# KK from keys laid with the halves exchanged, interleaved with KQ on four quarters of the array

**Profiler page.** How to read it: one execution, slowest core, us unless ns; L and a number is a source line. 1 busy time by engine, 2 the same in 40 slices (tenths; PEclk the granted TensorE clock), 3 DMA queues, 4 the chain that set the end, 5 groups by cost and what they waited for, 6 DMA issues and landing times.

```text
span 1089.8 us, 27301 instructions
## 1 busy us (share of the span) xinstructions
PE 974.7 (89%) x10964; PEld 841.9 (77%) x10965; DVE 508.5 (47%) x1098; ACT 298.1 (27%) x552; POOL 323.7 (30%) x589
## 2 busy tenths in 40 slices
PE   2264999999999998999999999999946999999995
PEld 2253787888788887888888788888845999999995
DVE  3865665466545654556445553333374222222221
ACT  2022232233322332323323223222310222222221
POOL 1112134333243332433333334332311122222221
PEclk8656999999999999999999999999975999999998
DMA  8594357755675576655765565443537611172110
GB/s 237 163 217 156 93 175 214 222 162 179 180 204 172 180 211 177 207 173 167 212 167 169 157 180 164 151 153 114 167 105 257 217 44 43 37 240 69 43 43 23
DMA packets 151160, 170.10 MB, mean 156 GB/s; under 512 B 109567, under 2 KB 115841, under 8 KB 151056
## 3 DMA queue, kind: packets, MB, share of 16 engines
q0 software_dynamic: 32800, 114.65, 32.1%
q1 hardware_dynamic: 118256, 53.94, 19.7%
HBM read 99.34 MB, written 69.40 MB: 155 GB/s over the span
## 4 chain that ended last, share of the span: by engine, by line
PE 80%; DVE 8%; DMA 6%; issue 2%; ACT 1%; POOL 1%; SPq 0%; DVEq 0%; POOLq 0%; ACTq 0%
PE bank L487 20%; PE bank L489 18%; PE bank L488 18%; PE bank L533 3%; PE bank L415 2%; PE bank L447 2%; PE bank L663 2%; PE bank L403 2%; PE bank L457 2%; PE bank L433 2%; DVE work L960 2%; PE bank L477 2%; PE bank L467 2%; DMA work<-we_in 2%; DVE work L964 1%
## 5 line engine op out<-in xcount | busy, mean ns | idle before, releaser
L487 PE MATMUL bank<-wbuf,x_hi 128*128 128x512 f32 (+1 forms) x582 | 247.9, 426 | 3.5 <-DVE x_lo L1287 1.3
L489 PE MATMUL bank<-wbuf,x_lo 128*128 128x512 f32 (+1 forms) x582 | 230.6, 396 | 0.0
L488 PE MATMUL bank<-wbuf,x_hi 128*128 128x512 f32 (+1 forms) x582 | 230.4, 396 | 0.0
L718 ACT ACTIVATE work<-bank 128x512 f32<-128x512 f32 (+1 forms) x193 | 105.1, 545 | 348.3 <-PE bank L489 198.9
L1356 POOL DMA_DIRECT2D expert_split_scratch<-work x128 | 70.3, 549 | 428.3 <-DVE work L1008 416.2
L487 PE MATMUL bank<-wbuf,g_hi 128*128 128x384 f32 (+1 forms) x488 | 173.1, 355 | 5.3 <-DVE g_lo L1297 2.6
L489 PE MATMUL bank<-wbuf,g_lo 128*128 128x384 f32 (+1 forms) x488 | 164.9, 338 | 0.0
L488 PE MATMUL bank<-wbuf,g_hi 128*128 128x384 f32 (+1 forms) x488 | 164.6, 337 | 0.0
L1008 DVE TENSOR_TENSOR work<-work 128x384 fp32r<-128x384 f32 x128 | 70.9, 554 | 144.6 <-ACT work L718 144.6
L487 PEld LDWEIGHTS bank<-wbuf,x_hi 128*128 128x128 f32 x582 | 111.0, 191 | 28.3 <-issue 2.9
L489 PEld LDWEIGHTS bank<-wbuf,x_lo 128*128 128x128 f32 x582 | 110.7, 190 | 26.0
(11 more groups left out here) (143 smaller groups left out, 1242.7 us busy)
## 6 DMA issues: line engine op xcount, KB each, us to landing
expert_split_scratch<-work POOLq DMA_DIRECT2D x256, 192.0 KB, 2.7
work<-we_in POOLq DMA_DIRECT2D x128, 192.0 KB, 3.4
work<-a_in POOLq DMA_DIRECT2D x24, 896.0 KB, 6.9
wbuf<-expert_split_scratch SPq DMA_DIRECT2D x24, 768.0 KB, 6.2
work<-wm_in POOLq DMA_DIRECT2D x18, 384.0 KB, 4.9
inverse_in_scratch<-work SPq DMA_DIRECT2D x24, 256.0 KB, 2.9
work<-a_in SPq DMA_DIRECT2D x6, 768.0 KB, 6.2
x_scratch<-work SPq DMA_DIRECT2D x48, 96.0 KB, 2.5
```

The lines of the kernel that those rows point to most:

```text
L487: pe.matmul(o, a_hi, w_hi, start=first, stop=False)
L488: pe.matmul(o, a_hi, w_lo, start=False, stop=False)
L489: return pe.matmul(o, a_lo, w_hi, start=False, stop=last)
L718: return act.activation(o, i, ACT.Copy)
```

**Old kernel.**

- time, median of 3: 1093.02 us
- profiled execution, its own time: 1091.77 us
- its span: 1089.8 us
- TensorE matmul busy: 974.7 us (89%)
- VectorE busy: 508.5 us (47%)
- ScalarE busy: 298.1 us (27%)
- GpSimd busy: 323.7 us (30%)
- share of TensorE in the chain that ended last: 80%
- share of VectorE in it: 8%
- mean granted clock: 0.94

**Reference program.**

```python
# delta-rule attention: B, H, S, D = 4, 8, 768, 48
k_n = k / (norm(k) + 1e-6)
for t in range(S):
    y[t] = q[t] @ state
    v_old = state^T @ k_n[t]
    state += beta[t] * outer(k_n[t], v[t] - v_old)
x = y as (3072, 384)
x = ((x @ w_a) * (x @ w_b)) @ w_out           # dense, width 1536
# top-1 of 8 experts per token, width 1024
out = gate * (relu(x @ w1[e]) @ w2[e])
```

**Change tried.** The keys for KK come from a new input that holds the same keys with the two partition halves exchanged. KK's product for output half h then reads its operands from the other half: with h = 0 rows 64 to 111 give output partitions 0 to 63, and with h = 64 rows 0 to 47 give partitions 64 to 127. KQ reads and writes the same half, as before. KQ of step n + 1 and KK of step n + 8 go out as one group, unit by unit two of KQ and two of KK, at KK's old place; KQ's old place, ahead of `b_products(t, 2)`, is empty. On VectorE `kq_mask(n + 1)` moves from behind the first `g_split` of the slot to behind the second. The first eight KK, ahead of slot 0, stay groups of their own, with keys in exchanged halves.

```diff
-                sp.dma_start(dst, a_in[:, n:n + 2, 0:KQ_W]).then_inc(s_kt[n // 2 % 2], 16)
+                sp.dma_start(dst, kt_in[:, n:n + 2, :]).then_inc(s_kt[n // 2 % 2], 16)
...
-                sp.dma_start(a_kt[:, n % 2, :], a_in[:, n, 0:KQ_W]).then_inc(s_kt[n % 2], 16)
+                sp.dma_start(a_kt[:, n % 2, :], kt_in[:, n, :]).then_inc(s_kt[n % 2], 16)
...
+            def kk_product(n, u, h):
+                k = kt_of(n)[CH - h:CH - h + HD, u * CH:(u + 1) * CH]
+                return pe.matmul(kk_bank(n)[h:h + CH, u * CH:(u + 1) * CH], k, k, start=True, stop=True)
...
+            def kq_product(n, u, h):
                 row = a_row[:, n % 2, :]
+                return pe.matmul(bank[0][h:h + CH, u * CH:(u + 1) * CH], row[h:h + HD, u * CH:(u + 1) * CH],
+                                 row[h:h + HD, KQ_W + u * CH:KQ_W + (u + 1) * CH], start=True, stop=True)
...
+            def kq_and_kk(n, m):
+                kq_waits(n)
+                kk_waits(m)
+                for u in range(U):
+                    for h in HALF:
+                        kq = kq_product(n, u, h)
+                    for h in HALF:
+                        kk = kk_product(m, u, h)
+                kq.then_inc(S["kqmm"], 1)
+                kk.then_inc(S["kk"], 1)
...
                     a_products(t, 2)
-                if n + 1 < STEPS:
-                    kq_products(n + 1)
                 if b:
                     b_products(t, 2)
                     g_transposes(t, 1)
                     out_products(t, 0)
                 if n + AHEAD < STEPS:
-                    kk_products(n + AHEAD)
+                    kq_and_kk(n + 1, n + AHEAD)
+                elif n + 1 < STEPS:
+                    kq_products(n + 1)
...
                     g_split(t, 0)
-                if a1:
-                    kq_mask(n + 1)
                 lo_piece(n, 3)
                 sub_part(n, MIDDLE)
...
                     g_split(t, 1)
+                if a1:
+                    kq_mask(n + 1)
                 sub_part(n, NEXT)
...
+        "kt_in": np.ascontiguousarray(np.roll(by_feature(k), CH, axis=0)),
```

More of the change, by code:

```diff
@@ L68, in constant_table, with build @@
     return t
-def build(nc, a_in, beta_in, wm_in, we_in, wg_in, mb_in, mid_in, const_in, out):
+def build(nc, a_in, kt_in, beta_in, wm_in, we_in, wg_in, mb_in, mid_in, const_in, out):
     x2 = nc.dram_tensor("x2_scratch", [N, D], F32).ap()
@@ L390, in _, with kk_waits @@
             HALF = (0, CH)
-            def kk_products(n):
+            def kk_waits(n):
                 if n < 8:
@@ L398, in kk_products, with kq_waits @@
                     pe.wait_ge(S["at"], 2 if n == 6 else 3 if n == 7 else n)
-                kt, o = kt_of(n), kk_bank(n)
+            def kk_product(n, u, h):
+                k = kt_of(n)[CH - h:CH - h + HD, u * CH:(u + 1) * CH]
+                return pe.matmul(kk_bank(n)[h:h + CH, u * CH:(u + 1) * CH], k, k, start=True, stop=True)
+            def kk_products(n):
+                kk_waits(n)
                 for u in range(U):
                     for h in HALF:
-                        k = kt[h:h + HD, u * CH:(u + 1) * CH]
-                        mm = pe.matmul(o[h:h + CH, u * CH:(u + 1) * CH], k, k, start=True, stop=True)
+                        mm = kk_product(n, u, h)
                 mm.then_inc(S["kk"], 1)
-            def kq_products(n):
+            def kq_waits(n):
                 pe.wait_ge(s_row[n % 2], 16 * (n // 2 + 1))
@@ L411, in kq_products @@
                     pe.wait_ge(S["kqm"], n)
+            def kq_product(n, u, h):
                 row = a_row[:, n % 2, :]
+                return pe.matmul(bank[0][h:h + CH, u * CH:(u + 1) * CH], row[h:h + HD, u * CH:(u + 1) * CH],
+                                 row[h:h + HD, KQ_W + u * CH:KQ_W + (u + 1) * CH], start=True, stop=True)
+            def kq_products(n):
+                kq_waits(n)
                 for u in range(U):
                     for h in HALF:
-                        mm = pe.matmul(bank[0][h:h + CH, u * CH:(u + 1) * CH],
-                                       row[h:h + HD, u * CH:(u + 1) * CH],
-                                       row[h:h + HD, KQ_W + u * CH:KQ_W + (u + 1) * CH], start=True, stop=True)
+                        mm = kq_product(n, u, h)
                 mm.then_inc(S["kqmm"], 1)
+            def kq_and_kk(n, m):
+                kq_waits(n)
+                kk_waits(m)
[6 more added lines that the diff above has]
+                kk.then_inc(S["kk"], 1)
             def r_and_qs(n):
```

**Outcome.** Run time went down by 1.4%.

The changed kernel takes 1078.34 us (median of 4 runs, 1077.49 to 1080.28) against 1093.71 us for the kernel before (median of 4 runs, one more than stood above): ratio 0.9861, 95% interval 0.9842 to 0.988. It is 1.4% faster, by about 15 us.

What follows compares the result with a forecast made beforehand. The prediction took TensorE to bound the slots where the change acts: 1093 us, less 16 for the combined group, plus 8 for stalls (9, 1 more behind, less 2 of existing waits), gives 1085 us, range 1078 to 1092.

Steps and rivals of the forecast that it cites:

- TensorE is what bounds the slots: Slots of 29.25 us: TensorE has almost no idle time (longest wait under 2 us), so less TensorE work shortens the slot.
- The gain per slot: KQ and KK on TensorE: 1.2 us combined instead of two slices of 1.17, 1.1 us less in 15 slots, 16 us.
- The stalls: TensorE before the x transposes: late mask delays the third g split, 1.4 us in the slot shown, 9 over slots 2-15.
- Slots 1 to 15 net: 16 us less from the combined group in 15 slots, against 9 us of stalls over slots 2 to 15.
- Behind slot 15: Stalls behind slots 2 to 15: 1 us more, less 2 us of waits that the kernel before already has.
- The sum: Whole kernel: 1093 - 16 + 8 = 1085 us; chance of faster by over 0.5% 0.62.
- The way to the other side: Combined group on TensorE: a common weight-loading path makes 64 records take both groups' time; only stalls stay, 1101 us; slower 0.06.

**Why the prediction was right, and where its terms were off.**

The main cause is that KQ and KK now work on all four quarters of the array at once. With the keys back in the same halves, and all else as in the change, their group took 2.01 us instead of 1.10, and the kernel 1090.27 us against 1091.9 for the kernel before timed beside it (ratio 0.9989, where the change has 0.9861). The full gain needs both parts of the change. Exchanged halves with two separate groups gave 1090.62 us (ratio 0.9986), with each group at its old 1.08 us from start to next start. Exchanged halves in one place, but KQ's products first and KK's behind them, gave a group of 1.84 us and 1084.0 us (ratio 0.9934). The Trainium skill, page "TensorEngine Tiling (Array Packing)", Key Properties, states that tiles operate independently, so that different ones can load weights and multiply in parallel; the alternating group agrees (64 records in 1.10 us), and the ordered one shows that the products must also stand next to each other. On the order, the Trainium skill, page "TensorE: Matmul & The Clock Gate", section "The mechanism" (under "What overlaps and what doesn't"), says that matmuls start and end in program order. The ordered group's 1.84 us agrees in the main; at its seam the trace has a few records of KK that start before the last ones of KQ.

Point by point (a slot is the stretch of TensorE's list that belongs to one step; a stall is the time by which the x transposes, near its end, come late because VectorE's third g split is not done):

- **TensorE is what bounds the slots.** Right. A slot without a new wait went from 29.23 to 27.94 us, all of it out of TensorE's work.
- **The gain per slot.** The prediction took 1.2 us for the combined group in place of two slices of 1.17, which is 1.1 us a slot and 16 us in all. The mechanism was right and the size low: the group took 1.10, and a slot without a stall is 1.29 us shorter (29.23 - 27.94). Of these the two groups of 1.08 give 1.06 us, and the rest is the 0.2 us that the dense products lost at each interruption by KQ. Over 15 slots that is 19.3 us.
- **The stalls.** The prediction was that the mask, waiting on VectorE for the combined group, pushes the inverse's NEXT steps, at_form and the third g split behind it, so that TensorE waits ahead of the x transposes: 1.4 us in slot 14, 9 us in slots 2 to 15. Measured: 1.33 us in slot 14, 10.3 in slots 2 to 15 (10.65 with slot 1). The pattern held too: 0.8 to 1.3 us in most slots, 0.3 in slots 1 and 13, none in slots 3, 11 and 15, where no NEXT steps stand; slot 7, of the same kind, had 0.76, there because ScalarE waited 4.14 us for the load of the sixth expert piece and VectorE 0.83 us for ScalarE. With the mask moved behind the x split, the stalls of slots 1 to 15 fell to 3.5 us, so the cause that was forecast is the main one. The kernel hardly gained by it (1075.78 us, ratio 0.9866): slots 1 to 15 won 4.5 of the 7.2 us, and slots 16 to 22 lost 1.9.
- **Slots 1 to 15 net.** Forecast were 16 less 9, 7 us. Measured, 19.3 less 10.65 is 8.7 us, and the traces differ by 8.7 there.
- **Behind slot 15.** The prediction had 1 us of further stalls there, less 2 us of waits that the kernel before already has, but counted as if they stood in slots 2 to 15. They stood in slots 16 to 21: 3.0 us before, 1.8 after. Those slots took 1.8 us less after the change. Three kernels with KQ and its mask in their new places had 198.0, 199.1 and 199.2 us for slots 16 to 22, and the two with both in their old places 198.8 and 199.8; so no effect of the new place can be told from the spread.
- **The start.** The prediction had no term for the new input. The first keys landed about 2 us earlier in all five kernels that load it (first product at 9.26 to 9.54 us against 11.32), and slot 1 began at 71.4 to 72.5 us against 73.74. That would put the start's share at 1 to 2 us, but it is not shown: it rests on one trace of the kernel before, and the kernel with the new input and the exchange alone has a ratio of 0.9986 (0.9967 to 1.0004), which can't be told from no gain.
- **The sum.** 8 us were forecast net and 15 measured, 13.5 in the spans. Those 13.5 are the 8 forecast, 3.3 more from the group and the dense products, 1.7 less for the larger stalls in slots 1 to 15, 0.8 more in slots 16 to 22 (1.8 against a net 1), 1.7 up to slot 1, and 1.3 in slot 23 and the experts, where the code is the same in both and the six traces lie between 339.2 and 341.6 us. So 8.7 of the 13.5 us are traced to the fused groups and their stalls, and the rest stays open. So the gain was nearly twice the forecast, and the time lies inside the range by 0.3 us only. The last three of these terms were not foreseen and nearly carried the time out of the range; that it stayed inside is in part luck.
- **The way to the other side**, that loading weights for every record is a common path and 64 records take as long as the two groups did, did not come: with 64 columns four quarters ran at the same pace for each quarter as two (64 records in 1.10 us, 32 in 1.08).

**What to carry to other kernels.**

Small products on two quarters of the array leave half of it free. A second group of products that is independent of the first could use it here at almost no cost in time (1.10 us for both, 1.08 for one), with its operands in the other partition half and its instructions alternating with the first group's. The other half alone, with the groups apart, brought nothing that could be measured, and without the alternation the gain in the kernel's time was about half. Before fusing two groups, follow what waited on the end of the earlier one: the consumer now waits for the end of both, and whatever stands behind it in that engine's order comes late, here by half of what the array won. When such a stall is removed, look for what comes next close behind it, here a transfer and the next step's first block. And compare the granted clock slot by slot before a difference of a microsecond is put down to the code.

**What the runs showed of the hardware.**

- Four quarters at 48 rows and 64 columns kept the pace of two: 64 records of float32 products in 1.10 us against 32 in 1.08, from start to next start.
- Two groups on disjoint quarters, one behind the other, took 1.84 us; 64 records on two quarters, alternating between the two groups, took 2.01 us. That 0.17 us lies between them I had not expected, and nothing here explains all of it; the overlap at the seam is what the trace shows.
- A break in a run of large products costs time beyond the small group itself: 4.45 against 4.23 us for eighteen dense products.
- Keys for a pair of steps from a narrow input of their own landed in 8.8 to 9.1 us, and out of wide rows of the shared input in 10.3 us. The count of packets on that queue fell by 512 (118256 to 117744). One trace of the kernel before stands against five.
- In slots 3, 7 and 11 TensorE stands idle for 1.76 us ahead of y_and_s in every trace. Behind that wait its granted clock fell to the lower of its two levels (1.2 of 2.4 GHz) in some of them and in others not. With the mask moved behind the x split it was 0.51 from 286.00 to 288.50 us, in slot 7, and with the change as it was that slot has 1.00 throughout. The fall costs 1.3 to 1.4 us: slot 7 took 31.41 us before (clock 1.00) and 32.71 with the halves exchanged but the groups and the mask at their old places (0.95), slot 11 took 34.05 (0.95) and 32.67 (1.00). The kernel before and the changed kernel have it in the same two slots, 3 and 11, so their comparison does not hang on it.
